# The late attention probabilities turned by VectorE and through DRAM, and a group's q and k asked a step apart

## The edit

For the eighteen late doubles TensorE's six transposes and ScalarE's copy from PSUM are gone. VectorE turns the normalised probabilities in 32x32 blocks into `blocked`, one DMA (384 KB, pieces of 768 bytes) writes it to DRAM, and four DMAs read it back, one for each block of 32 keys (two asked by SyncE, two by ScalarE's queue), into `blocks_t`, which lies where `probs_t` was. The mix takes its moving operand from there. At a chunk's first step the scoring is put first and the value product is started before the gate product; at a chunk's end the last mix comes behind the last down product. A group's q blocks are asked in the even step and its k blocks in the odd step after, behind the write and the reads. Cut: new names, and the unchanged inside of `load_group`.

```diff
+        blocked = place("blocked", A_ATT, [P, P // BLOCK, 2 * UB, BLOCK])
+        blocks_t = place("blocks_t", att_at[0] - 2 * UB * P * 4, [P, P // BLOCK, 2 * UB, BLOCK])
+        probs_dram = nc.dram_tensor("probs_dram", (P // BLOCK, P, 2 * UB * BLOCK), F32).ap()
...
+        def write_blocks(eng, d):
+
+            eng.wait_ge(probs_blocked, d.late)
+            if d.late > 1:
+                eng.wait_ge(probs_moved, d.moves - MOVES_IN)
+            eng.dma_start(probs_dram[:, :, :].rearrange("b p n -> p b n"),
+                          blocked[:, :, :, :].rearrange("p b m n -> p b (m n)")).then_inc(probs_written, 16)
+
+        def read_blocks(eng, d, keys):
+
+            eng.wait_ge(probs_written, 16 * d.late)
+            eng.wait_ge(mixed, d.n)
+            for b in keys:
+                eng.dma_start(blocks_t[b * BLOCK:(b + 1) * BLOCK, :, :, :].rearrange("c a m n -> c a (m n)"),
+                              probs_dram[b, :, :].rearrange("(a c) n -> c a n", c=BLOCK)).then_inc(probs_moved, 16)
...
             for s in range(CHUNKS * STEPS):
-                if s % 2 == 0:
-                    i = s // 2 + FIRST_DOUBLES
-                    if i + 1 < DOUBLES:
-                        load_v(sp, i + 1)
-                    if i == FIRST_DOUBLES:
-                        load_group(sp, 1, 1)
-                    elif i < DOUBLES - 2 and i % BATCH_DOUBLES >= BATCH_DOUBLES - 2 and i >= BATCH_DOUBLES:
-                        load_group(sp, i // BATCH_DOUBLES + 1, i % 2)
+                i = s // 2 + FIRST_DOUBLES
+                if s % 2 == 0 and i + 1 < DOUBLES:
+                    load_v(sp, i + 1)
+                if s % 2 == 1 and BATCH_DOUBLES <= i < DOUBLES:
+                    d = Double(i)
+                    write_blocks(sp, d)
+                    read_blocks(sp, d, range(2))
+                to, source = ((q_blocks, q), (k_blocks, k))[s % 2]
+                if i == FIRST_DOUBLES:
+                    load_group(sp, 1, 1, to, source)
+                elif i < DOUBLES - 2 and i % BATCH_DOUBLES >= BATCH_DOUBLES - 2 and i >= BATCH_DOUBLES:
+                    load_group(sp, i // BATCH_DOUBLES + 1, i % 2, to, source)
...
             def mix(d, gates=0):
 
                 pe.wait_ge(d.v_in, V_IN * d.v_loads)
-                pe.wait_ge(turned_out, 2 * d.n + 2)
+                if d.natural:
+                    pe.wait_ge(turned_out, 2 * d.n + 2)
+                else:
+                    pe.wait_ge(probs_moved, d.moves)
...
+                            if not d.natural:
+                                to = to.rearrange("d (a n) -> d a n", n=BLOCK)
+                                turned_probs = blocks_t[:, 2 * p:2 * p + 2, r * UB + i, :]
+                            mm = pe.matmul(to, d.v[:, i, head], turned_probs, start=True, stop=True)
...
-                    if f == 0:
+                    if f == 0 and d and s > 0:
+                        score(d)
+                        up(s, f, 1, x_off, w, doubles_before(c) - 1, range(2))
+                        up(s, f, 0, x_off, w, doubles_before(c))
+                        up(s, f, 1, x_off, w, None, range(2, KT))
+                    elif s > 0:
+                        up(s, f, 0, x_off, w, doubles_before(c) if f == 0 else mixes)
+                        if d and d.natural:
+                            fill(d)
+                        up(s, f, 1, x_off, w)
...
-                    if to_turn and s > 1:
+                    if to_turn and s > 1 and to_turn.natural:
                         turn(to_turn)
...
+                down(c, s, f, w)
                 if to_mix:
                     mix(to_mix, s + 1)
-                down(c, s, f, w)
...
                     if to_turn:
-                        turned_copy(to_turn)
+                        if to_turn.natural:
+                            turned_copy(to_turn)
+                        else:
+                            read_blocks(act, to_turn, range(2, P // BLOCK))
...
+            def block_probs(d):
+
+                dve.wait_ge(normed, 2 * d.n + 2)
+                if d.late > 1:
+                    dve.wait_ge(probs_written, 16 * (d.late - 1))
+                dve.transpose(blocked[:, :, :, :].rearrange("p b m n -> p m b n"),
+                              probs_a[:, :, :].rearrange("p r (m b n) -> p (r m) b n", b=P // BLOCK, n=BLOCK)
+                              ).then_inc(probs_blocked, 1)
...
                     if to_turn:
                         normalise(to_turn, 0, 2)
+                        if not to_turn.natural:
+                            block_probs(to_turn)
```

More of the change, by code:

```diff
@@ L43 @@
 GROUP_IN = 2 * 8 * 16
+MOVES_IN = 4 * 16
 BATCH_DOUBLES = 2 * COLS
@@ L203, in attention_mlp_program @@
         turned, turned_out = sem("turned"), sem("turned_out")
+        probs_blocked, probs_written, probs_moved = sem("probs_blocked"), sem("probs_written"), sem("probs_moved")
         mixed, mixed_hi, mixed_lo = sem("mixed"), sem("mixed_hi"), sem("mixed_lo")
@@ L383, in __init__ @@
                 self.late = n - BATCH_DOUBLES + 1
+                self.moves = MOVES_IN * (n - BATCH_DOUBLES + 1)
                 self.group_arrived = GROUP_IN * (n // BATCH_DOUBLES)
@@ L503, in load_qk, with load_group @@
             load_k(eng, i)
-        def load_group(eng, b, group):
+        def load_group(eng, b, group, to, source):
             if b > 1:
@@ L512, in load_group @@
                 eng.wait_ge(filled, FIRST_DOUBLES)
[L513 to L521, removed]
+            for r in range(2):
+                for j in range(2):
+                    at = slice((2 * r + j) * BLOCK, (2 * r + j + 1) * BLOCK)
+                    for p in range(2):
+                        eng.dma_start(
+                            to[group][at, p, 0:SEQ].rearrange("c (t d) -> c t d", d=BLOCK),
+                            source[b, 4 * group + 2 * p + r, :, j * BLOCK:(j + 1) * BLOCK].rearrange(
+                                "(t c) d -> c t d", c=BLOCK)).then_inc(blocks_in[group], 16)
         def load_v(eng, i):
@@ L614, in _ @@
             load_v(sp, FIRST_DOUBLES)
-            load_group(sp, 1, 0)
+            load_group(sp, 1, 0, q_blocks, q)
+            load_group(sp, 1, 0, k_blocks, k)
             load_weights(0)
@@ L694, in score @@
                     pe.wait_ge(k_turned, d.late)
-                if not d.early:
+                if not d.early and d.n <= BATCH_DOUBLES:
                     pe.wait_ge(turned_out, 2 * d.n)
@@ L739, in mix @@
                             head = slice((2 * p + r) * HD, (2 * p + r + 1) * HD)
[L740 to L743, removed]
+                            to = ps[r * HD:(r + 1) * HD, d.mix_bank, p * UQ + i * QB:p * UQ + (i + 1) * QB]
+                            turned_probs = d.turned[:, r, i * P + p * QB:i * P + (p + 1) * QB]
+                            if not d.natural:
+                                to = to.rearrange("d (a n) -> d a n", n=BLOCK)
+                                turned_probs = blocks_t[:, 2 * p:2 * p + 2, r * UB + i, :]
+                            mm = pe.matmul(to, d.v[:, i, head], turned_probs, start=True, stop=True)
                 mm.then_inc(mixed, 1)
@@ L770, in up_first, with up @@
                     mm.then_inc((gated, valued)[side], 1)
-            def up(s, f, side, x_off, w, mixes=None):
+            def up(s, f, side, x_off, w, mixes=None, tiles=range(KT)):
                 if mixes:
                     pe.wait_ge(mixed_lo, mixes)
-                pe.wait_ge(gv_hi_ready, s + 1)
-                pe.wait_ge(gv_lo_ready, s + 1)
-                pe.wait_ge((gate_ready, hid_ready)[side], s)
+                if tiles[0] == 0:
+                    pe.wait_ge(gv_hi_ready, s + 1)
+                    pe.wait_ge(gv_lo_ready, s + 1)
+                    pe.wait_ge((gate_ready, hid_ready)[side], s)
                 dst = bank((GATE_BANK, VALUE_BANK)[side], 0, w)
-                for t in range(KT):
+                for t in tiles:
                     cols = slice((side * KT + t) * P, (side * KT + t + 1) * P)
@@ L784, in up @@
                                         t == 0, t == KT - 1)
-                mm.then_inc((gated, valued)[side], 1)
+                if tiles[-1] == KT - 1:
+                    mm.then_inc((gated, valued)[side], 1)
             def down(c, s, f, w):
@@ L807, in chunk @@
                     d = double_of(c, f)
-                    if f == 0:
+                    if f == 0 and d and s > 0:
[9 more added lines that the diff above has]
+                    else:
                         pe.wait_ge(mixed_lo, doubles_before(c))
-                    if s > 0:
-                        up(s, f, 0, x_off, w, mixes)
                     mixes = None
[L813 to L818, removed]
                     if to_mix:
```

## What the kernel has to compute

```python
# q, k, v: (4, 8, 576, 64), window 64
scores = scale * q @ k.T
scores = where((rel >= 0) & (rel < 64), scores, -1e9)
attn = exp(scores - max) / (sum + 1e-9)
x = (attn @ v) as (2304, 512)               # heads side by side
x = (sigmoid(x @ w_gate) * (x @ w_val)) @ w_out   # 512 -> 1536 -> 512
x = ((x @ w_a) * (x @ w_b)) @ w_out2              # 512 -> 1536 -> 512
```

## The kernel as it stood

| what | value |
|---|---|
| profiled execution: its own time, its span | 928.4 us, 926.5 us |
| TensorE matmul (PE) busy | 920.1 us, 99% |
| TensorE weight load (PEld) busy | 852.9 us, 92% |
| VectorE (DVE) busy | 630.5 us, 68% |
| ScalarE (ACT) busy | 462.9 us, 50% |
| chain that ended last, share on PE | 98% |
| 54 to 80 us: DVE busy, DMA share, moved | 23.16 of 26 us, 1.05, 305 GB/s |
| 80 to 105 us: DVE busy, DMA share, moved | 19.37 of 25 us, 0.99, 315 GB/s |
| 127 to 160 us: DVE busy, DMA share, moved | 25.01 of 33 us, 1.04, 276 GB/s |
| 216 to 240 us: DVE busy, DMA share, moved | 17.33 of 24 us, 0.59, 187 GB/s |

### Profiler output for the unedited kernel

One profiled execution on the slowest core, in us unless ns is written; L12 is line 12 of the kernel. 1 busy time (PEld: TensorE's weight loads), 2 busy tenths in 40 slices (PEclk: granted clock), 3 DMA queues, 4 the chain that ended last, 5 costly groups with the idle time before them and its releaser, 6 DMA issues.

```text
span 926.5 us, 16870 instructions
## 1 busy us (share of the span) xinstructions
PE 920.1 (99%) x6197; PEld 852.9 (92%) x6197; DVE 630.5 (68%) x1314; ACT 462.9 (50%) x914; POOL 187.0 (20%) x270
## 2 busy tenths in 40 slices
PE   8999999999999999999999999999999999999998
PEld 6999988888888888888999999999999999999998
DVE  7698787576676667556667375757676758564757
ACT  7787667665676567434344244515253334334232
POOL 4344343333323225246322000000000000000000
DMA  9999689875998739736853586766887676866663
GB/s 207 253 255 354 177 230 289 226 221 189 263 251 267 215 108 268 266 138 215 316 206 103 207 333 245 261 239 250 302 312 248 245 263 244 325 245 250 229 249 136
DMA packets 175073, 222.36 MB, mean 240 GB/s; under 512 B 108688, under 2 KB 129680, under 8 KB 172688
## 3 DMA queue, kind: packets, MB, share of 16 engines
q1 hardware_dynamic: 158048, 170.42, 57.0%
q0 software_dynamic: 15200, 50.34, 16.7%
q10 hardware_dynamic: 1744, 0.52, 0.3%
HBM read 178.78 MB, written 42.47 MB: 239 GB/s over the span
## 4 chain that ended last, share of the span: by engine, by line
PE 98%; DVE 1%; DMA 0%; issue 0%; ACTq 0%; DVEq 0%
PE ps L748 17%; PE ps L750 16%; PE ps L749 16%; PE ps L889 14%; PE ps L887 14%; PE ps L888 14%; PE ps L740 2%; PE ps L703 2%; PE ps L716 2%; DMA k_nat<-in_k 0%; DVE probs_b L1227 0%; DVE q_t L1265 0%; PE ps L677 0%; PE ps L678 0%; DVE row_inv L1254 0%
## 5 line engine op out<-in xcount | busy, mean ns | idle before, releaser
L748 PE MATMUL ps<-x_hi,gv_hi 128*128 128x512 f32 (+2 forms) x488 | 178.7, 366 | 0.8 <-DVE neg_max L1227 0.8
L750 PE MATMUL ps<-x_hi,gv_lo 128*128 128x512 f32 (+2 forms) x488 | 178.0, 365 | 0.0
L749 PE MATMUL ps<-x_lo,gv_hi 128*128 128x512 f32 (+2 forms) x488 | 177.9, 365 | 0.0
L887 PE MATMUL ps<-xc,wc 128*128 128x384 f32 x504 | 170.2, 338 | 0.0
L888 PE MATMUL ps<-xc,wc 128*128 128x384 f32 x504 | 170.2, 338 | 0.0
L889 PE MATMUL ps<-xc,wc 128*128 128x384 f32 x504 | 170.2, 338 | 0.0
L1413 DVE TENSOR_TENSOR tt<-ps,tt 128x384 f32<-128x384 f32 x108 | 59.1, 556 | 83.5 <-PE ps L889 83.1
L889 PE MATMUL ps<-wc,hc_lo 128*128 128x256 f32 x378 | 106.9, 283 | 0.0
L887 PE MATMUL ps<-wc,hc_hi 128*128 128x256 f32 x378 | 106.9, 283 | 0.0
L888 PE MATMUL ps<-wc,hc_hi 128*128 128x256 f32 x378 | 106.9, 283 | 0.0
L251 POOL DMA_DIRECT2D w_raw<-in_moe_w_gate x60 | 45.7, 762 | 300.7 <-DVE wo_lo L1304 295.0
(11 more groups left out here) (116 smaller groups left out, 1673.0 us busy)
## 6 DMA issues: line engine op xcount, KB each, us to landing
wc<-wprep SPq DMA_DIRECT2D x54, 1024.0 KB, 6.9
wc<-wprep SPq DMA_DIRECT2D x54, 768.0 KB, 5.7
wprep<-p_out SPq DMA_DIRECT2D x18, 1792.0 KB, 7.0
w_raw<-in_moe_w_gate POOLq DMA_DIRECT2D x60, 256.0 KB, 4.1
w_raw<-in_moe_w_val POOLq DMA_DIRECT2D x60, 256.0 KB, 5.0
w_raw<-in_moe_w_out POOLq DMA_DIRECT2D x60, 256.0 KB, 5.2
v_nat<-in_v SPq DMA_DIRECT2D x40, 128.0 KB, 6.3
xr<-x_dram SPq DMA_DIRECT2D x3, 1536.0 KB, 10.2
```

The lines of the kernel that those rows point to most:

```text
L748: pe.matmul(dst, w_h, m_h, start=first, stop=False)
L749: pe.matmul(dst, w_h, m_l, start=False, stop=False)
L750: return pe.matmul(dst, w_l, m_h, start=False, stop=last)
L887: pe.matmul(dst, s_h, m_h, start=opens, stop=False, skip_group_check=True)
```

## Forecast, written ahead of the run

TensorE, busy 99% of the span, was taken to bound the kernel: 928.3 us less 11.7 for eighteen turns plus about 4 of waits gives 920.6, say 920 us, in a range of 915 to 928.

## Timing with the edit

The edit cost 5.4% of the run time.

The changed kernel takes 979.11 us (977.76 to 981.26), against 928.7 us: 1.054 times as long (95% interval 1.052 to 1.057), 50 us slower where 8 us faster had been forecast.

What follows compares the result with a forecast made beforehand.

Steps and rivals of the forecast that it cites:

- a turn cost it 0.65 us: On TensorE, one late double's turn was put at about 0.65 us; eighteen removed save 11.7 us.
- as estimated at 1.0: VectorE's added block transpose of 768 elements: about 1.0 us, eighteen times, in steps where it idles about as long.
- 6.3 each had been feared: Write and read through DRAM: one 128 KB load takes 6.3 us under this traffic; the slow case gave each transfer that or more.
- "tight" with 10 us of room: Between the blocks at about 145.1 us and the mix at about 155.3 us, 10 us remain for two transfers in series.
- "in all about 4 us": TensorE's expected waits in the 384-wide first chunk, steps with group loads and three chunk ends, about 4 us together.
- The way to the other side: At every mix, transfers of 6.3 us or more cause waits, 55 us in all; a third reaching the end gives about 935 us.

## Looking back

### Why the prediction was wrong

**Main cause.** The path through DRAM put two waits in front of TensorE's late mixes, 46.4 us in all in the trace: one for the blocks read back, one for a sigmoid of ScalarE, which stood in its queue behind the write's landing. Six of these waits were followed by stretches at half the clock, about 12 us more. With both away the kernel took 948.2 us instead of 979.1; with only the reads' wait away 969.2, with only ScalarE's away 984.5 (one run each). With the turns put back on TensorE and the rest of the change kept it took 931.2 us.

**What held.** TensorE bounds the stage, and a turn cost it 0.65 us: where a turn stood, its matmuls now follow 0.22 us apart (217.35, 217.57 us). VectorE's block transpose takes 0.98 us, as estimated at 1.0, and TensorE's waits for VectorE from 40 to 480 us come to 1.0 us in all, for another tile. Single transfers were not longer than assumed: the write lands in 4.0 us, the reads in 2.8 and 3.4 (medians), where 6.3 each had been feared.

The Trainium skill (DMA: Bandwidth & Descriptors, "Anatomy of one DMA") gives, for a transfer that GpSimd asks, about 2.0 us fixed plus the bytes at 436 GB/s, an estimate of 2.9 us for this write and 2.2 us for a read. Asked by GpSimd, the shortest took 3.0 and 2.2 us, which agrees; asked by SyncE and ScalarE, as in the change, the shortest took 2.6 and 2.1 us. The medians lie above: 3.8 and 2.4 us, and 4.0 and 3.2 us.

**The step that failed** is the pricing of the waits: "tight" with 10 us of room, "in all about 4 us", where 46.4 us were measured. The places were named rightly: the first chunk (14.0 us), the steps with group loads (23.7 us) and the chunk ends (2.1 us) hold 39.8 of them. The price was wrong, and four things in it.

- The room was read from one double in the middle of a 512-wide chunk, and holds for those (9.1 to 11.7 us). The first chunk's doubles, and the first and last of every chunk, had 5.6 to 7.7 us, less than write and read take together in most of them. Where the mix was put a step later, the waits for the reads fell to 3.0 us (1.4 with GpSimd's queue), so those waits came from a room too short for the path.
- The time to ask was left out. An issue holds SyncE's queue 0.5 us in the median and up to 2.6 in a burst, a half group of eight loads 4.3 to 9.5 us, and writes went out up to 11.8 us after their blocks. It was not the whole cause: with the write asked from GpSimd's queue within 0.3 us of the blocks, the kernel took 986.2 us and TensorE still waited 51 us. The Trainium skill (same page, "Rules for kernel authors") says that spreading transfers over the issuing engines saves only issue time, since they share the same DMA engines; that run agrees, with 51 us of waiting left.
- The wait for the landing cost nothing in the sum, as if it were idle time. Whoever asks the reads must stand in its queue until the write has landed, and each queue had work that TensorE needs soon. ScalarE held back sigmoids and weight halves; GpSimd, in its turn, the next weights. With the mix later, ScalarE's 104 us behind the write still cost TensorE 23.6 us through the weight halves, and the kernel took 967.6 us.
- The clock was left out. After a wait of 7 us TensorE ran for 4.6 us at a granted clock of 0.51, about 1.2 instead of 2.4 GHz. There are six such stretches (79.4 to 82.7, 99.8 to 103.1, 160.1 to 164.6, 187.4 to 191.9, 290.4 to 294.3 and 411.9 to 417.2 us), with 24.7 us of TensorE's busy time; at full clock half of that, 12.4 us, would do. TensorE's busy time grew by 0.8 us although about 11.7 us of turns went, and these 12.5 us match the slow stretches; no run took the clock alone.

The way to the other side that the prediction named, 55 us of waits at every mix with ScalarE and SyncE in line behind the write, is close to what happened, though not by its own condition: the transfers took less than its 6.3 us each, and 11 of the 18 mixes waited, 46.4 us in all. A slower kernel was given a chance of 0.12, and the time of this way was put at 935 us on the ground that a third of the waiting would reach the end. Here all of it did: TensorE, 99% busy before, stood idle 48.7 us longer, and the clock came on top.

The new order at the chunks' starts and ends and the group loads a step apart had been taken as free. Together they cost 2.8 us: with the turns put back, 931.2 against 928.45 us. Added up over the spans, as an estimate, 926.5 - 11.7 (turns) + 46.4 (waits) + 12.4 (clock) + 2.8 = 976.4 us, against 976.0.

**What stays open.** With both waits away 948.2 us are left, not the expected 917 to 926. TensorE's idle time there is 29.1 us (6.4 before the change). Of this 6.7 us are the last double's wait for its own reads, which stayed. VectorE waits 13.6 us for k blocks and 19.9 us for the write, which goes out up to 20.6 us late, while SyncE stands 87.1 us behind the landings. That fits a third queue that stands behind the write as ScalarE's did, but no run has freed that queue alone, and none tells it from the added traffic.

### What to carry to other kernels

Work taken off a saturated engine is worth its time only if the detour that replaces it fits in the shortest room, not the typical one: list the room for each instance, at the edges of loops above all, and set against it issue, write, landing, issue and read in series. Ask of each queue that will wait for a landing what it has to do next, and for whom. When two waits end at the same instruction, taking one away shows little; take away both before either is called harmless.

### What the runs showed of the hardware

The queues that asked differed little in the middle and more at the end: from the write's issue to the last read's landing the median of the eighteen doubles was 8.7 us from GpSimd (7.3 to 16.4) and 9.2 us from SyncE and ScalarE (6.2 to 11.2). And the releaser that the profile names can be the wrong one of two: a mix that used none of the reads was put down to them, while the sigmoid had ended 0.1 us before it.
